# Routing counts of a mixture of experts: running sums on TensorE instead of on VectorE

## The diff under test

TensorE now makes the running counts in one group of 13 products that accumulate in one bank: the triangle over all tiles, and then for each tile the matrix of ones with that tile's one-hot, repeated over all later tiles. A thirteenth tile of zeros holds the totals. The copy, the four doubling steps, the addition of the two parts and four memsets on VectorE are gone, and a memset of the zero tile is added. The sum over the experts is a product with a constant triangle (`before8`, made by GpSimd among the other constants) and one reduction. `iota_row` becomes bf16. `keep_clock(24)` keeps its place behind the products.

```diff
--- before.py
+++ after.py
@@ -52,7 +52,6 @@
     TINY = 1.1754944e-38
     ZK = 32
     HC = 64
-    PAD = 8
     assert MAX_SLOTS % 2 == 1 and FE == 2 * 512 and 2 * D == P and S % (2 * P) == 0 and CD * 2 == NH and GN == HALF and KR <= P and MR <= ZK
 
     inv_dram = nc.dram_tensor("row_inverse_scratch", (2, S), F32).ap()
@@ -72,10 +71,11 @@
         coef = keep("coef", [P, 8])
         gates = keep("gates", [P, CD, 2 * E])
 
-        iota_row = keep("iota_row", [P, P])
+        iota_row = keep("iota_row", [P, P], BF16)
         iota_slot = keep("iota_slot", [P, MAX_SLOTS])
         iota_tile = keep("iota_tile", [P, TILES])
         rank8 = keep("rank8", [P, E])
+        before8 = keep("before8", [P, E + 1, E], BF16)
         tok_sixth = keep("tok_sixth", [P, TILES])
         tok_rest = keep("tok_rest", [P, TILES])
         tri_b = keep("tri_b", [P, P], BF16)
@@ -147,11 +147,11 @@
             r_max = sb("r_max", [P, TILES])
             r_rank = sb("r_rank", [P, TILES])
             r_eq = sb("r_eq", [P, TILES, E])
-            r_onehot = sb("r_onehot", [P, TILES, E], BF16)
-            r_cum = [sb(f"r_cum{i}", [P, PAD + TILES + 1, E]) for i in range(2)]
+            r_onehot = sb("r_onehot", [P, TILES + 1, E], BF16)
             r_cmp = sb("r_cmp", [P, E, TILES])
             r_ntile = sb("r_ntile", [P, E])
-            r_start = [sb(f"r_start{i}", [P, PAD + E + 1, 1]) for i in range(2)]
+            r_fan = sb("r_fan", [P, E + 1, E])
+            r_start = sb("r_start", [P, E + 1])
             r_base = sb("r_base", [P, TILES, E])
             r_pos = sb("r_pos", [P, TILES])
             r_posi = sb("r_posi", [P, TILES], I32)
@@ -686,12 +686,15 @@
             tile_logits(GROUPS - 1, 2, last=True)
 
 
-            pe.wait_ge(route_const, 8)
-            pe.wait_ge(onehot_made, 1)
-            pe.matmul(ps_o[:, 0:TILES * E], ones_b[:], r_onehot[:].rearrange("p t e -> p (t e)"),
-                      start=True, stop=True).then_inc(prefixed, 1)
-            pe.matmul(ps_p[:, 0:TILES * E], tri_b[:], r_onehot[:].rearrange("p t e -> p (t e)"),
-                      start=True, stop=True).then_inc(prefixed, 1)
+            pe.wait_ge(route_const, 9)
+            pe.wait_ge(onehot_made, 2)
+            pe.matmul(ps_o[:, 0:(TILES + 1) * E], tri_b[:], r_onehot[:].rearrange("p t e -> p (t e)"),
+                      start=True, stop=False)
+            for t in range(TILES):
+                mm = pe.matmul(ps_o[:, (t + 1) * E:(TILES + 1) * E], ones_b[:],
+                               r_onehot[:, t, :].unsqueeze(1).to_broadcast([P, TILES - t, E]),
+                               start=False, stop=(t == TILES - 1))
+            mm.then_inc(prefixed, 1)
             keep_clock(24)
             for half in range(2):
                 pe.wait_ge(spread_made, half + 1)
@@ -1185,15 +1188,6 @@
                 ins.then_inc(route, 1)
                 dve.wait_ge(route, steps[0])
 
-            def prefix_sum(pair, length):
-
-                (src, dst), reach = pair, 1
-                while reach < length - 1:
-                    link(dve.tensor_tensor(dst[:, PAD:PAD + length, :], src[:, PAD:PAD + length, :],
-                                           src[:, PAD - reach:PAD + length - reach, :], ALU.add))
-                    src, dst, reach = dst, src, 2 * reach
-                return src[:, PAD:PAD + length, :]
-
             def over_e(ap):
                 return ap.unsqueeze(2).to_broadcast([P, TILES, E])
 
@@ -1203,38 +1197,32 @@
             dve.wait_ge(logit_made, START + TILES)
             for signal in x2_out:
                 dve.wait_ge(signal, 16 * START + 16 * GROUPS)
-            dve.wait_ge(route_const, 8)
+            dve.wait_ge(route_const, 9)
+            dve.memset(r_onehot[:, TILES, :], 0.0).then_inc(onehot_made, 1)
 
             link(dve.tensor_reduce(r_max[:], lg, AX.X, ALU.max))
             link(dve.tensor_tensor(r_eq[:], lg, over_e(r_max[:]), ALU.is_equal))
             link(dve.tensor_tensor(r_eq[:], r_eq[:], rank8[:].unsqueeze(1).to_broadcast([P, TILES, E]), ALU.mult))
             link(dve.tensor_reduce(r_rank[:], r_eq[:], AX.X, ALU.max))
-            dve.tensor_tensor(r_onehot[:], rank8[:].unsqueeze(1).to_broadcast([P, TILES, E]), over_e(r_rank[:]),
-                              ALU.is_equal).then_inc(onehot_made, 1)
-            for pair in (r_cum, r_start):
-                for tile in pair:
-                    link(dve.memset(tile[:], 0.0))
+            dve.tensor_tensor(r_onehot[:, 0:TILES, :], rank8[:].unsqueeze(1).to_broadcast([P, TILES, E]),
+                              over_e(r_rank[:]), ALU.is_equal).then_inc(onehot_made, 1)
             dve.tensor_tensor(r_shift[:], lg, over_e(r_max[:]), ALU.subtract).then_inc(shifted, 1)
-            dve.wait_ge(onehot_made, 1)
-            link(dve.tensor_tensor(r_eq[:], r_onehot[:], og, ALU.mult))
+            dve.wait_ge(onehot_made, 2)
+            link(dve.tensor_tensor(r_eq[:], r_onehot[:, 0:TILES, :], og, ALU.mult))
             dve.tensor_reduce(r_gate[:], r_eq[:], AX.X, ALU.add).then_inc(gate_made, 1)
 
+            ranks = ps_o[:, 0:(TILES + 1) * E].rearrange("p (t e) -> p t e", e=E)
             dve.wait_ge(prefixed, 1)
-            link(dve.tensor_copy(r_cum[0][:, PAD + 1:PAD + TILES + 1, :], ps_o[:, 0:TILES * E].rearrange(
-                "p (t e) -> p t e", e=E)))
-            cum = prefix_sum(r_cum, TILES + 1)
-            link(dve.tensor_tensor(r_cmp[:], cum[:, TILES, :].unsqueeze(2).to_broadcast([P, E, TILES]),
+            link(dve.tensor_tensor(r_cmp[:], ranks[:, TILES, :].unsqueeze(2).to_broadcast([P, E, TILES]),
                                    iota_tile[:].unsqueeze(1).to_broadcast([P, E, TILES]), ALU.is_gt))
             link(dve.tensor_reduce(r_ntile[:], r_cmp[:], AX.X, ALU.add))
 
-            link(dve.tensor_scalar(r_start[0][:, PAD + 1:PAD + E + 1, 0], r_ntile[:], 1.0, None, ALU.add))
-            start = prefix_sum(r_start, E + 1)
-            dve.wait_ge(prefixed, 2)
-            link(dve.tensor_tensor(r_base[:], cum[:, 0:TILES, :], ps_p[:, 0:TILES * E].rearrange(
-                "p (t e) -> p t e", e=E), ALU.add))
-            link(dve.scalar_tensor_tensor(out=r_base[:], in0=start[:, 0:E, 0].unsqueeze(1).to_broadcast([P, TILES, E]),
-                                          scalar=float(P), in1=r_base[:], op0=ALU.mult, op1=ALU.add))
-            link(dve.tensor_tensor(r_base[:], r_base[:], r_onehot[:], ALU.mult))
+            link(dve.scalar_tensor_tensor(out=r_fan[:], in0=r_ntile[:].unsqueeze(1).to_broadcast([P, E + 1, E]), scalar=1.0,
+                                          in1=before8[:], op0=ALU.add, op1=ALU.mult))
+            link(dve.tensor_reduce(r_start[:], r_fan[:], AX.X, ALU.add))
+            link(dve.scalar_tensor_tensor(out=r_base[:], in0=r_start[:, 0:E].unsqueeze(1).to_broadcast([P, TILES, E]),
+                                          scalar=float(P), in1=ranks[:, 0:TILES, :], op0=ALU.mult, op1=ALU.add))
+            link(dve.tensor_tensor(r_base[:], r_base[:], r_onehot[:, 0:TILES, :], ALU.mult))
             link(dve.tensor_reduce(r_pos[:], r_base[:], AX.X, ALU.add))
             link(dve.tensor_copy(r_posi[:], r_pos[:]))
             link(dve.tensor_single_scalar(r_sloti[:], r_posi[:], 7, ALU.logical_shift_right))
@@ -1254,7 +1242,7 @@
                                   ALU.is_equal).then_inc(spread_made, 1)
 
             link(dve.tensor_tensor(r_scmp[:], iota_slot[:].unsqueeze(2).to_broadcast([P, MAX_SLOTS, E]),
-                                   start[:, 1:E + 1, 0].unsqueeze(1).to_broadcast([P, MAX_SLOTS, E]), ALU.is_ge))
+                                   r_start[:, 1:E + 1].unsqueeze(1).to_broadcast([P, MAX_SLOTS, E]), ALU.is_ge))
             link(dve.tensor_reduce(r_sexp[:], r_scmp[:], AX.X, ALU.add))
             link(dve.tensor_scalar(slot_expert[:], r_sexp[:], float(E - 1), None, ALU.min))
             dve.tensor_tensor(slot_new[:, 1:MAX_SLOTS], slot_expert[:, 1:MAX_SLOTS],
@@ -1433,9 +1421,13 @@
                     pool.iota(table[:], pattern, base=base, channel_multiplier=step,
                               **imprecise).then_inc(route_const, 1)
                 pool.memset(ones_b[:], 1.0).then_inc(tri_made, 1)
+                pool.memset(before8[:], 1.0).then_inc(tri_made, 1)
                 pool.wait_ge(route_const, 7)
-                pool.wait_ge(tri_made, 2)
+                pool.wait_ge(tri_made, 3)
                 pool.tensor_copy(tri_b[:], tri[:]).then_inc(route_const, 1)
+
+                pool.affine_select(out=before8[:], in_=before8[:], pattern=[[1, E + 1], [-1, E]],
+                                   compare_op=ALU.is_gt, fill=0.0, base=0, channel_multiplier=0).then_inc(route_const, 1)
 
             pool.sem_inc(y_stored, START)
             pool.memset(ident[:], 0.0).then_inc(ident_made, 1)
```

## The computation

```python
x = attention(q, k, v, proj)          # 1536 tokens x 512
x = rational(x @ w_in) @ w_out
logits = x @ w_gate                   # 1536 x 8
e_idx = np.argmax(logits, axis=1)
for e in range(8):
    mask = e_idx == e
    h = np.maximum(x[mask] @ w1[e], 0.0)
    out[mask] = gate_w[mask, None] * eom[mask, e, None] * (h @ w2[e])
```

## Where the time went without the edit

| what | value |
|---|---|
| time, median of 3 runs | 815.45 us (813.78 to 815.61) |
| the profiled execution: its time / its span | 813.4 us / 811.4 us |
| TensorE busy (matmul) | 782.8 us, 96% of the span |
| VectorE busy | 660.4 us, 81% |
| ScalarE busy | 590.2 us, 73% |
| GpSimd busy | 348.1 us, 43% |
| chain that ended last | TensorE 91%, VectorE 4% |

### One profiled run, no edit

One profiled execution on the slowest core, in us unless ns is written; L12 is line 12 of the kernel. 1 busy time (PEld: TensorE's weight loads), 2 busy tenths in 40 slices (PEclk: granted clock), 3 DMA queues, 4 the chain that ended last, 5 costly groups with the idle time before them and its releaser, 6 DMA issues.

```text
span 811.4 us, 16548 instructions
## 1 busy us (share of the span) xinstructions
PE 782.8 (96%) x5050; PEld 676.2 (83%) x5050; DVE 660.4 (81%) x1101; ACT 590.2 (73%) x1046; POOL 348.1 (43%) x319
## 2 busy tenths in 40 slices
PE   8999999999999999999999999987999999999995
PEld 6888888888888888999999999966888888888884
DVE  5777777777775999987787877757999999999972
ACT  4666766766766888866776776642898898988873
POOL 5366466465463322222222222212357665575452
PEclk9999999999999999999999999997999999999999
DMA  5667687788754320100000010055781113416940
GB/s 129 138 147 170 151 178 166 134 185 174 146 126 120 96 79 14 40 1 1 13 26 0 0 39 0 0 192 175 257 296 53 35 43 141 143 45 231 360 126 1
DMA packets 75236, 88.64 MB, mean 109 GB/s; under 512 B 34355, under 2 KB 51459, under 8 KB 75204
## 3 DMA queue, kind: packets, MB, share of 16 engines
q1 hardware_dynamic: 72004, 80.11, 37.2%
q0 software_dynamic: 3040, 8.13, 3.2%
q10 hardware_dynamic: 160, 0.00, 0.0%
HBM read 108.82 MB, written 8.18 MB: 144 GB/s over the span
## 4 chain that ended last, share of the span: by engine, by line
PE 91%; DVE 4%; issue 1%; ACT 1%; POOL 1%; DMA 1%; DVEq 0%; POOLq 0%
PE ps_s L585 17%; PE ps_t L753 13%; PE ps_s L730 13%; PE ps_t L603 10%; PE ps_o L512 9%; PE ps_t L498 8%; PE ps_o L603 5%; PE ps_s L483 4%; PE ps_s L485 4%; PE ps_s L739 2%; PE ps_p L461 2%; PE ps_p L468 1%; DVE mask_st L1017 1%; PE ps_o L717 1%; PE ps_p L644 1%
## 5 line engine op out<-in xcount | busy, mean ns | idle before, releaser
L1463 POOL TENSOR_TENSOR g_lo<-num_b,g_hi 128x384 fp32r<-128x384 f32 x64 | 65.6, 1025 | 207.2 <-ACT g_hi L876 119.7
L585 PE MATMUL ps_s<-xT,win_hi 128*128 (+1 forms) x512 | 132.7, 340 | 0.0
L1022 DVE TENSOR_REDUCE row_max<-ps_s 128x1 f32<-128x768 f32 x96 | 91.0, 947 | 45.0 <-PE ps_s L485 44.9
L1299 DVE TENSOR_TENSOR w_lo<-w_raw,w_hi 128x1024 fp32r<-128x1024 f32 x76 | 125.1, 1702 | 2.3 <-ACT w_hi L933 0.5
L797 ACT ACTIVATE probs<-ps_s,exp_bias,exp_scale 128x768 f32<-128x768 f32 x96 | 95.4, 994 | 9.1 <-DVE exp_bias L1034 8.9
L585 PEld LDWEIGHTS ps_s<-xT,win_hi 128*128 128x128 f32 x512 | 92.4, 188 | 3.7 <-issue 0.3
L803 ACT ACTIVATE probsT<-ps_t 128x384 f32<-128x384 f32 x96 | 47.4, 493 | 60.3 <-PE ps_t L498 60.3
L585 PE MATMUL ps_s<-xT,win_lo 128*128 (+1 forms) x256 | 86.1, 337 | 0.0
L498 PE MATMUL ps_t<-ident,probs 128*128 128x128 f32 x576 | 80.3, 276 | 0.9 <-DVE probsT L1048 0.9
L512 PE MATMUL ps_o<-probsT,v_raw 128*64 128x128 f32 x1152 | 76.3, 277 | 1.9 <-DVE probsT L1048 1.9
L933 ACT ACTIVATE w_hi<-w_raw 128x1024 fp32r<-128x1024 f32 x76 | 76.7, 1062 | 1.8 <-DMA w_raw<-in_moe_w_dram 1.6
(11 more groups left out here) (210 smaller groups left out, 1982.9 us busy)
## 6 DMA issues: line engine op xcount, KB each, us to landing
w_raw<-in_moe_w_dram SPq DMA_DIRECT2D x152, 512.0 KB
xT<-x_st SPq DMA_DIRECT2D x32, 192.0 KB, 4.0
scale_row<-row_inverse_scratch SPq DMA_DIRECT2D x32, 191.8 KB, 3.6
win_raw<-in_moe_w_in_dram SPq DMA_DIRECT2D x16, 256.0 KB, 4.1
x_sb<-in_moe_w_out_dram SPq DMA_DIRECT2D x16, 256.0 KB, 2.7
qk_raw<-in_q_dram SPq DMA_DIRECT2D x16, 192.0 KB, 3.3
qk_raw<-in_k_dram SPq DMA_DIRECT2D x16, 192.0 KB, 4.1
v_raw<-in_v_dram SPq DMA_DIRECT2D x16, 192.0 KB, 3.2
```

The lines of the kernel that those rows point to most:

```text
L585: mm = pe.matmul(h_bank[f % 4], a[w], xT[:, c, blocks, l, :], start=(c == 0 and n == 0), stop=(c == CD - 1 and n == 2))
L1022: dve.tensor_reduce(row_max[:, c:c + 1], ps_s[c % 2][:, :, 0:HALF], AX.XY, ALU.max).then_inc(maxed, 1)
L1299: dve.tensor_tensor(w1_lo[par][:, c, :], w1_raw[:, c, :], w1_hi[par][:, c, :].bitcast(F32), ALU.subtract).then_inc(w1_lo_made, 1)
```

## On the chip

About level: a run takes 0.30% less time than it did.

| | before | after |
|---|---|---|
| median of 10 runs | 815.18 us (813.02 to 815.83) | 812.51 us (811.58 to 813.77) |
| ratio | | 0.9970, 95% interval 0.9961 to 0.9979 |
| profiled execution, time / span | 813.4 / 811.4 us | 812.01 / 810.1 us |

The kernel became faster by 2.7 us, 0.3%. The profiled execution of before was 1.8 us under that kernel's median, so the two traces stand only 1.3 us apart. That has to be kept in mind with every difference between them.

A forecast was written before the change was run, and what follows sets the result against it. The routing stage was taken to bound, TensorE waiting for VectorE's chain; of 1.6 us saved there, 0.1 to 0.2 us reach the gather, the rest becoming a wait for TensorE. Forecast 815.1 us, range 812.9 to 817.6 us.

The forecast's parts named there:

- VectorE is about 1.6 us shorter: Routing stage: VectorE reaches the first half of r_oh_row about 1.6 us sooner, near 553 us instead of 554.56 us.
- the 13 counting products at 1.4 us: TensorE's counts in the routing stage: VectorE waits for 13 products, about 0.11 us each at half clock, 1.4 us for all.
- the saving is held back: TensorE in the routing stage: keep_clock(24) stands between counts and table, so the rest of VectorE's 1.6 us becomes a wait.
- 0.1 to 0.2 us reach the gather: End of the routing stage: of 1.6 us saved on VectorE, 0.1 to 0.2 us come through at the gather.
- the end of keep_clock: TensorE before the table products: keep_clock(24) begins about 1.3 us later and ends near 556.5 us.
- The 0.6 us for the table products themselves: TensorE after keep_clock(24): 12 table products follow without a gap from near 556.5 us and end near 557.1 us.
- the clock rises at the same moment: Granted clock in the routing stage: at half until about 553.2 us, as before, so half the 1.3 us delay is made up.
- The feared case: Clock rises later, keep_clock(24) runs wholly at half clock: gather some 4 us later, 819 us; slower by over 0.3% had 0.12.

## Afterwards

### Why the prediction was wrong

The forecast was 815.1 us, practically no change, with a range from 812.9 us; the kernel took 812.51 us against 815.18 us.

**The main cause of the outcome is two gains of about equal size, 0.73 and 0.63 us; the traces show no more than these 1.36 us of the 2.67 us between the medians.** One is the routing stage: from the one-hot matrix to the slot table that starts the first gather it takes 9.75 us in place of 10.48 us. The other has nothing to do with routing: with bf16 for one constant and room for another, the tiles behind them lie at other addresses, and each of 16 slots of the expert stage then takes 12.25 us in place of 12.29 us, 0.63 us in all. With nothing but these two declarations changed, no work and no wait, the slots already stood 12.25 us apart and the ratio was 0.9990 (0.9981 to 0.9999). Why that distance changes is open.

By medians, the side changes alone (the two constants, with VectorE's and TensorE's work as before) took 813.85 us beside 814.91 us for the kernel before, 1.06 us less, and the full change, in other runs, took 1.34 us less than that. The intervals of the two ratios, 0.9976 to 0.9994 and 0.9961 to 0.9979, overlap a little, so the shares are good to some 0.7 us and no better. Of the 1.06 us, 0.4 us lie outside the slots, and of the 1.34 us, 0.6 us lie outside the 0.73 us of the routing stage: they are not located.

Two things could make the remaining 1.3 us, and neither is shown. The first is the clock ahead of the routing stage: in a second execution of the kernel before it fell to half for 3.4 us at 538.1 us, and the one-hot matrix came 1.15 us later than in the first and 1.56 us later than in the kernel after. Whether that is rarer in executions of the new kernel is not known; the mean granted clock over its ten executions, 0.989, is that of the kernel before over 53 others, so it did not spend clearly less time at half clock in all. The second is the clock within the stage. The new kernel waits for TensorE's products that keep the clock. With the clock at half for 6.8 us they took 8.11 us; where it was at half for 3.4 us, in kernels that still count on VectorE, they took 6.9 to 7.0 us. By an estimate from these figures the new kernel would then gain up to 1.8 us in the stage in place of 0.73 us, but no trace has it so.

**Step: VectorE is about 1.6 us shorter. Right way, too small.** r_oh_row, from which TensorE makes the slot table, came 2.53 us sooner behind the one-hot matrix. The step put the 13 counting products at 1.4 us; they took 0.65 us and cost VectorE an idle time of 0.35 us.

**Step: the saving is held back, as TensorE works in order and keep_clock(24), the products that only keep the clock, stands between the counts and the table. Right, and shown.** VectorE idles 1.71 us for the table in the kernel after. With keep_clock halved this idle time is gone and slot_gather starts 7.95 us after the one-hot matrix in place of 9.75 us. With the old sum over the experts put back, VectorE's work is 0.3 us longer and the table not a bit later (9.71 us).

**Step: 0.1 to 0.2 us reach the gather. Mis-sized; it was 0.73 us.** The term that was too large is the end of keep_clock: it was forecast 9.5 us behind the one-hot matrix (556.5 us), and the table products began 8.99 us behind it. Its delay was put at 1.3 us; it was 0.54 us (it began 1.05 us after the one-hot matrix in place of 0.51 us), as a counting product costs 0.050 us at half clock and not 0.11 us. And its length of 8.31 us was counted to its very end, while the first table product had begun 8.15 us after its start. Both come from reading a group's length: six table products "in 0.34 us" were divided by six, though such a figure also holds the time that the last product takes to run through, once for the group. The 0.6 us for the table products themselves held, but by luck: from start to start the 12 take 0.35 us, and the rest of the 0.55 us until VectorE reads the table is the last one's run through. From start to start a product is 0.029 us at full clock. The Trainium skill, in "TensorE: Matmul & The Clock Gate", section "Weight-path perf modes — Fast Weight Load (FWL) and DoubleRow", says that 128 weights of a type other than fp32 are loaded in a faster way. These weights are bf16 and 128 wide, and the 0.029 us from product to product agree with it; no run here turned that way of loading off.

**Step: the clock rises at the same moment. Right.** It rose 6.2 us behind the one-hot matrix before and 6.3 us after. The feared case, a later rise and some 819 us, appeared in no trace of the kernel after; its ten times end at 813.77 us.

**Step left out: what else moves with the diff.** The sum put everything outside the routing stage at nothing, without a reason; the side changes alone took 1.06 us off, 0.6 us of it over the slots. With 0.1 to 0.2 us of gain on a median of 815.45 us the sum gives 815.3 us; where the other 0.2 us of the forecast of 815.1 us come from is not said. It also took one trace for the kernel: that execution was 1.8 us under the median, and another one of the same kernel had a span 1.6 us longer. The 0.41 us by which the trace of the kernel after reached the one-hot matrix sooner belong to the runs and not to the change: the last product of the dense layer's first half (L585) started at 530.7 us in the first trace of the kernel before, at 530.3 us in its second trace and at 530.4 us in the trace of the kernel after.

### What to carry to other kernels

Before shortening an engine's chain, look at what stands in the queue of the engine it hands to: products that only keep the clock up become a wait as soon as the real work arrives early, and should be cut with it (here 24 to 12 made the table 1.8 us sooner), but then the idle time behind them grows and can cost the clock: of the 1.8 us the median shows 0.8 us. Two shortenings of one chain do not add up when another engine is 0.7 us behind; run each alone. And for a change worth 1 us in 800, compare a build in which only declarations differ: moved addresses alone came with 0.6 us here. When a product's price is taken from a profile, divide the distance between starts, not a group's length, by the count.

### What the runs showed of the hardware that was not expected

- The same 24 fp32r products of 128x512 take 5.46 or 5.50 us per slot, depending on what else is in the program. Moving addresses, with TensorE's instructions unchanged, went from 12.29 to 12.25 us a slot; with 12 products taken out ahead of the loop, at the same declarations, the first slots stood 12.25 us apart and from the third of the 16 on 12.29 us. The other programs keep one value over nearly all their slots. What in the chip makes the difference is open.
- bf16 products of 128x57 with new weights each follow one another every 0.029 us at full clock, and the counting products of 104 down to 8 columns every 0.050 us on average at half clock.
- The clock falls at other points from run to run of one kernel: in one execution of the kernel before it was at half for 3.4 us from 538.1 us and again for 3.4 us from 548.3 us, in another it was at full until 546.4 us and then at half for 6.8 us. The Trainium skill, in "TensorE: Matmul & The Clock Gate", section "Part 1: The HAM clock gate (the "warmup" mystery)", says that the point of change is not tied to the kernel's start and varies from run to run. The traces agree.
